# First products of a two-stage feed-forward kernel as seven block products over pairs of token blocks

## The chip, the cores and the metric

The kernel runs on one core of one Trainium2 chip. The metric is the device time of one execution in microseconds (us). PE is TensorE (matrix products), DVE is VectorE, ACT is ScalarE, POOL is GpSimd, SP only issues DMAs.

## The reference

Linear attention (4 batches, 8 heads, 576 tokens, head width 64) with a root-mean-square norm gives x of 2304 tokens by 512. Two feed-forward stages follow:

```
h = x @ w_in                                    # 512 -> 2048
g = maximum(h, 0) + alpha * minimum(h, 0)
x = g @ w_out                                   # 2048 -> 512
P = exp(logits - max), logits = x @ w_gate      # 8 experts; 8 rounds of row and column scaling
for e in range(8):
    out += P[:, e:e+1] * (maximum(x @ w1[e], 0) @ w2[e])    # 512 -> 1024 -> 512
```

## The kernel before, in words

All large products are made to nearly fp32 precision from operands split into a high part (rounded to the type fp32r) and a low part (what is left): each product is three matmuls, high by high, high by low, low by high. x stands transposed in SBUF, split once (`xhi`, `xlo`). The hidden width is cut into ten sets of 1024: two of the first stage (the MLP sets) and one for each expert. The weights of a set fit into SBUF (`whi`, `wlo`). Loops: sets outside, inside them six blocks of 384 tokens, inside them eight chunks of 128 hidden columns.

For each chunk PE makes a first product (`first_product`, twelve matmuls of 384 columns, L715 to L717) into one of three hidden banks of PSUM, and two chunks later the second product of the chunk (L732 to L734): twelve matmuls of 384 columns in an MLP set, nine of 512 for an expert. `one_block` writes this order out. In between, ACT takes the high part of the hidden tile (L403, experts; L398, MLP) and DVE the low part (L589; L529). In an MLP set DVE first makes the leaky activation in two operations (L522 and L525, both read PSUM). At the end of a block DVE adds the sums to `acc` (L603 for experts).

Weights are loaded and split once for each set: SP loads chunks into a ring of four, ACT makes the high part (L349) when PE has read a chunk for the last time, POOL the low part (L310). PE stands in loops over blocks and sets.

Attention comes first, in 16 turns (a batch and a pair of heads each) over PE, ACT and DVE; the first three first products of block 0 stand between its last steps. Its last copies are the high part of x on ACT (L380) and the low part on DVE (L508).

```
def one_block(first, second, after_first=None, after_second=None):
    for i in range(FT + LAG):
        if i < FT:
            first(i)
```

## Time and profile before

| | |
|---|---|
| median of 3 runs | 2113.61 us (2113.57 to 2119.0) |
| span of the profiled execution | 2114.2 us |
| PE busy | 2093.3 us, 11080 matmuls |
| DVE, ACT, POOL busy | 582.7, 409.9, 224.1 us |
| bytes moved by DMA | 61.17 MB |

The span runs from the first to the last instruction on the core. The profile prints no device time of its own for this execution; its span is 0.6 us over the median of the runs. A matmul's record lasts longer than the distance to the next one, since matmuls overlap, so what a matmul costs is read from start to start.

### The profile page before, as it was taken

The page shows a single profiled execution, that of the slowest core. Times are in us where ns is not written, and L with a number is a line of the kernel's source. Part 1 is how long each engine was busy: PE and PEld are TensorE (multiplying, and loading weights), DVE is VectorE, ACT ScalarE, POOL GpSimd, SP SyncE. Part 2 cuts the span into 40 slices and gives each one's busy share as a digit, 9 for nine tenths or more (in the row PEclk, how much of TensorE's full clock was granted, in tenths as well). Part 3 has the DMA queues.
Part 4 walks back from the last instruction along what each step waited for, and adds up shares of the span by engine and source line. Part 5 has one row for each costly group of instructions (what it writes and reads, how often), then busy time and mean ns, then how long its engine had stood idle before and what let it go on. Part 6 is the DMA issues. An engine that isn't in the chain of part 4 may idle for free.

```text
span 2114.2 us, 28921 instructions
## 1 busy us (share of the span) xinstructions
PE 2093.3 (99%) x11080; PEld 1937.1 (92%) x11080; DVE 582.7 (28%) x1022; ACT 409.9 (19%) x750; POOL 224.1 (11%) x126
## 2 busy tenths in 40 slices
PE   7999999999999999999999999999999999999999
PEld 7899999999999999999989999999999989999998
DVE  5844444442512121121211212122121211212121
ACT  6721132123111211121121112111211121111111
POOL 3100031014000300120020003000300030012000
PEclk9999999999999999999999999999999999999999
...
DMA packets 67079, 61.17 MB, mean 29 GB/s; under 512 B 4320, under 2 KB 54512, under 8 KB 67056
## 3 DMA queue, kind: packets, MB, share of 16 engines
...
q10 hardware_dynamic: 720, 0.03, 0.0%
...
## 4 chain that ended last, share of the span: by engine, by line
PE 95%; DVE 2%; ACT 1%; issue 1%; DMA 0%; DVEq 0%; SPq 0%; ACTq 0%
PE ps L733 16%; PE ps L715 16%; PE ps L734 16%; PE ps L717 16%; PE ps L716 16%; PE ps L732 16%; DVE ssq L497 1%; DVE xlo L508 1%; ACT xhi L380 0%; PE ps L788 0%; DVE xs L502 0%; DVE kvd L491 0%; DMA acc<-in_v 0%; PE ps L677 0%; PE ps L797 0%
## 5 line engine op out<-in xcount | busy, mean ns | idle before, releaser
L715 PE MATMUL ps<-xhi,whi 128*128 (+1 forms) x1920 | 645.5, 336 | 0.0
L717 PE MATMUL ps<-xhi,wlo 128*128 (+1 forms) x1920 | 645.2, 336 | 0.0
L716 PE MATMUL ps<-xlo,whi 128*128 (+1 forms) x1920 | 643.5, 335 | 0.0
L589 DVE SCALAR_TENSOR_TENSOR hlo<-ps,hhi 128x384 fp32r<-128x384 f32 x384 | 214.2, 558 | 1076.1 <-ACT hhi L403 1076.1
L734 PE MATMUL ps<-whi,hlo 128*128 128x512 f32 x1152 | 453.8, 394 | 0.0
L733 PE MATMUL ps<-wlo,hhi 128*128 128x512 f32 x1152 | 453.3, 393 | 0.0
L732 PE MATMUL ps<-whi,hhi 128*128 128x512 f32 x1152 | 448.6, 389 | 0.0
L403 ACT ACTIVATE hhi<-ps 128x384 fp32r<-128x384 f32 x384 | 189.1, 492 | 1328.7 <-PE ps L717 1328.7
L715 PEld LDWEIGHTS ps<-xhi,whi 128*128 128x128 f32 x1920 | 360.6, 188 | 12.7 <-issue 0.2
L716 PEld LDWEIGHTS ps<-xlo,whi 128*128 128x128 f32 x1920 | 360.4, 188 | 12.2
L717 PEld LDWEIGHTS ps<-xhi,wlo 128*128 128x128 f32 x1920 | 360.2, 188 | 0.0
L310 POOL TENSOR_TENSOR wlo<-raw,whi 128x1024 fp32r<-128x1024 f32 x80 | 192.1, 2417 | 1513.9 <-ACT whi L349 1513.9
L734 PEld LDWEIGHTS ps<-whi,hlo 128*128 128x128 f32 x1152 | 216.0, 188 | 45.9
L733 PEld LDWEIGHTS ps<-wlo,hhi 128*128 128x128 f32 x1152 | 216.0, 188 | 38.7
L732 PEld LDWEIGHTS ps<-whi,hhi 128*128 128x128 f32 x1152 | 216.5, 188 | 37.3
L603 DVE SCALAR_TENSOR_TENSOR acc<-ps,gate,acc 128x512 f32 x126 | 88.3, 751 | 169.1 <-PE ps L734 169.1
L732 PE MATMUL ps<-hhi,whi 128*128 128x384 f32 x384 | 128.5, 335 | 1.9 <-DVE xlo L508 1.4
L734 PE MATMUL ps<-hhi,wlo 128*128 128x384 f32 x384 | 128.3, 334 | 0.0
L733 PE MATMUL ps<-hlo,whi 128*128 128x384 f32 x384 | 128.3, 334 | 0.0
L398 ACT ACTIVATE hhi<-act 128x384 fp32r<-128x384 f32 x96 | 50.6, 527 | 268.6 <-DVE act L525 268.6
L522 DVE TENSOR_SCALAR neg<-ps,alphaT 128x384 f32<-128x384 f32 x96 | 59.1, 616 | 152.0 <-PE ps L717 152.0
L349 ACT ACTIVATE whi<-raw 128x1024 fp32r<-128x1024 f32 x76 | 79.8, 1055 | 19.6 <-PE ps L734 18.2
...
## 6 DMA issues: line engine op xcount, KB each, us to landing
raw<-in_moe_w SPq DMA_DIRECT2D x128, 256.0 KB, 2.8
...
gcol<-in_g_norm ACTq DMA_DIRECT2D x2, 0.2 KB, 4.3
```

The source lines that it names most:

```text
L310: nc.gpsimd.tensor_tensor(wlo[:, f, :], raw[:, f % RAW, :], whi[:, f, :].bitcast(F32), ALU.subtract).then_inc(w_lo, 1)
L349: nc.scalar.activation(whi[:, f, :], raw[:, f % RAW, :], ACT.Copy).then_inc(w_hi, 1)
L403: nc.scalar.activation(hhi[:, f % HRING, :], hbank[f % HRING][:, 0:TOK], ACT.Relu).then_inc(h_hi, 1)
L522: nc.vector.tensor_scalar(neg[:, :], h, 0.0, alphaT[:, a:a + 1], ALU.min, ALU.mult)\
L589: nc.vector.scalar_tensor_tensor(hlo[:, f % HRING, :], hbank[f % HRING][:, 0:TOK], 0.0, hhi[:, f % HRING, :].bitcast(F32), ALU.max, ALU.su ...
L603: done = nc.vector.scalar_tensor_tensor(dst, ybank[t][:, :], share, dst, ALU.mult, ALU.add)
L715: nc.tensor.matmul(dst, ahi, bhi, start=i == 0, stop=False)
L716: nc.tensor.matmul(dst, ahi, blo, start=False, stop=False)
L717: last = nc.tensor.matmul(dst, alo, bhi, start=False, stop=i == len(pairs) - 1)
L732: nc.tensor.matmul(dst, ahi, bhi, start=f == 0, stop=False)
L733: nc.tensor.matmul(dst, ahi, blo, start=False, stop=False)
L734: return nc.tensor.matmul(dst, alo, bhi, start=False, stop=f == FT - 1)
```

## The change

Tokens are taken in three pairs of blocks of 384. For a pair and a chunk of 128 + 128 hidden columns (columns f and f + 512 of a set) the first product is a product of two 2 by 2 block matrices: token blocks by halves of the 512 inputs, and halves of the inputs by the two column groups. Instead of eight block products it takes seven (M1 to M7), of sums of blocks. A block product is 2 x 3 = 6 matmuls of 384 columns. A pair, a set and a chunk are a unit: 42 matmuls of 384 columns in first products where four tiles took 48 before. There are 3 x 10 x 4 = 120 units.

The loops are turned round: stage, then pair, then set, then chunk, all unrolled. So the weights of a chunk are loaded, and their sums and parts made, once for each of the three pairs. The pieces:

- SP loads both column groups of both weights for each unit (1 MB), two units ahead.
- POOL makes four weight differences (`differences`), and the low parts of three plain blocks, of the four differences and of the second weights.
- ACT makes the high parts of the same, copies the block products M1, M1+M6 and M5 out of PSUM, and makes the high parts of four hidden tiles.
- DVE adds up three of the four hidden tiles (`block_sum`), applies the leaky activation from SBUF, and makes four low parts.
- For each of the six stages (three pairs by MLP and experts) the seven factors of x are summed and split anew (`first_sums`, `last_sums`, `factor_high`, `factor_low`, 768 elements each). x itself is kept unsplit. The first stage's factors are made after attention has ended (their slots lie over its inputs); the later ones in the last unit of the stage before ("coming").
- Second products all have tokens on the partitions: 36 matmuls of 512 columns in a unit, 6 for each of six token tiles, accumulated over both MLP sets or over an expert's four chunks. The output of the MLP is turned back by 72 fp32 transposes, and the logits are 18 x 4 fp32 products.
- PE's order in unit u: M1, M2, second product of tile 0 of unit u-1, M6, tile 1, M5, tile 2, M7, tile 3, M3, tile 4, M4, tile 5.
- PE waits for the small constants (alpha, w_gate) before attention.
- The order of token columns in x follows attention's tiles, so stores are cut into more pieces.

The diff, cut to its core and moved to the left:

```
+PRODUCTS = 7
+M1, M2, M6, M5, M7, M3, M4 = range(PRODUCTS)
+A11, A12, S2, S1, S3, S4, A22 = range(PRODUCTS)
+B22, B11, B21, T1, T2, T3, T4 = range(PRODUCTS)
+WEIGHT_OF = {M1: B11, M2: B21, M6: T2, M5: T1, M7: T3, M3: B22, M4: T4}
...
-def weight_lo(s, f):
-    pool.wait_ge(w_hi, s * FT + (f + 1))
-    nc.gpsimd.tensor_tensor(wlo[:, f, :], raw[:, f % RAW, :], whi[:, f, :].bitcast(F32),
-                            ALU.subtract).then_inc(w_lo, 1)
+def differences(u):
+    r = raw1[:, u % 2].rearrange("p k c -> p (k c)")
+    b12, b22, b11, b21 = (r[:, j * KW:(j + 1) * KW] for j in range(4))
+    pool.wait_ge(raw1_in[u % 2], 32 * (u // 2 + 1))
+    if u >= 1:
+        pool.wait_ge(t_lo, u)
+    nc.gpsimd.tensor_tensor(tt[:, 0, :], b12, b11, ALU.subtract).then_inc(t_ready, 1)
+    nc.gpsimd.tensor_tensor(tt[:, 2, :], b22, b12, ALU.subtract).then_inc(t_ready, 1)
+    pool.wait_ge(t_ready, 4 * u + 2)
+    nc.gpsimd.tensor_tensor(tt[:, 1, :], b22, tt[:, 0, :], ALU.subtract).then_inc(t_ready, 1)
+    pool.wait_ge(t_ready, 4 * u + 3)
+    nc.gpsimd.tensor_tensor(tt[:, 3, :], b21, tt[:, 1, :], ALU.subtract).then_inc(t_ready, 1)
+def first_low(u):
+    r = raw1[:, u % 2].rearrange("p k c -> p (k c)")
+    pool.wait_ge(b_hi, u + 1)
+    nc.gpsimd.tensor_tensor(w1l[:, u % 2, B22:T1, :].rearrange("p m c -> p (m c)"), r[:, KW:4 * KW],
...
+                            ALU.subtract).then_inc(b_lo, 1)
+    pool.wait_ge(t_hi, u + 1)
+    nc.gpsimd.tensor_tensor(w1l[:, u % 2, T1:, :].rearrange("p m c -> p (m c)"),
...
+                            ALU.subtract).then_inc(t_lo, 1)
+def second_low(u):
+    pool.wait_ge(w2_hi, u + 1)
+    nc.gpsimd.tensor_tensor(w2l[:, u % 2].rearrange("p i d -> p (i d)"),
...
+                            ALU.subtract).then_inc(w2_lo, 1)
+for u in range(1, UNITS):
+    if u + 1 < UNITS:
+        differences(u + 1)
+        first_low(u + 1)
+    second_low(u)
...
+def step(u):
+    coming = starts_stage(u + 1)
+    s = stage_of(u) + 1
+    sc.wait_ge(m_done, PRODUCTS * u + M1 + 1)
+    nc.scalar.activation(m1s[:, :], chain_bank(u), ACT.Copy).then_inc(snap, 1)
...
+    if 1 <= u < UNITS - 1:
+        first_high(u + 1)
+    if coming:
+        factor_high(s, A11)
+        factor_high(s, A12)
+    hidden_high(u, 0, C11)
...
+    sc.wait_ge(m_done, PRODUCTS * u + M6 + 1)
+    nc.scalar.activation(u2s[:, :], chain_bank(u), ACT.Copy).then_inc(snap, 1)
...
+    if 1 <= u < UNITS - 1:
+        sums_high(u + 1)
+    if coming:
+        factor_high(s, S2)
+        factor_high(s, S1)
+    sc.wait_ge(m_done, PRODUCTS * u + M5 + 1)
+    nc.scalar.activation(m5s[:, :], side_bank(u), ACT.Copy).then_inc(snap, 1)
...
+    if u >= 1:
+        second_high(u)
+    hidden_high(u, 1, C22)
...
+    if coming:
+        factor_high(s, S3)
+    hidden_high(u, 2, C12)
...
+    if coming:
+        factor_high(s, S4)
+    hidden_high(u, 3, C21)
...
+    if coming:
+        sc.wait_ge(m_done, PRODUCTS * u + M3 + 1)
+        factor_high(s, A22)
+sc.wait_ge(q_turned, TURNS)
+sc.wait_ge(kv_done, TURNS)
+for i in range(PRODUCTS):
+    factor_high(0, i)
+for u in range(UNITS):
...
+def factor_low(s, i):
...
+    nc.vector.tensor_tensor(xc[:, slot_of(s, i), 1], src, xc[:, slot_of(s, i), 0].bitcast(F32),
+                            ALU.subtract).then_inc(xc_lo, 1)
...
+def leaky(u, n, j, src):
+    nc.vector.tensor_scalar(neg[:, :], src, 0.0, alphaT[:, a:a + 1], ALU.min, ALU.mult)\
+        .then_inc(neg_ready, 1)
+    dve.wait_ge(neg_ready, 4 * u + n + 1)
+    nc.vector.scalar_tensor_tensor(cb[:, j, :], src, 0.0, neg[:, :], ALU.max, ALU.add)\
+        .then_inc(act_ready, 1)
+def hidden_low(u, n, j):
+    src = chain_bank(u) if j == C21 and not mlp(u) else cb[:, j, :]
+    dst, high = hh[:, u % 2, 1, j, :], hh[:, u % 2, 0, j, :].bitcast(F32)
+    dve.wait_ge(h_hi, 4 * u + n + 1)
+    if mlp(u):
+        nc.vector.tensor_tensor(dst, src, high, ALU.subtract).then_inc(h_lo, 1)
+    else:
+        nc.vector.scalar_tensor_tensor(dst, src, 0.0, high, ALU.max, ALU.subtract).then_inc(h_lo, 1)
+def block_sum(u, n, j, product, bank, add, kept):
+    dve.wait_ge(m_done, PRODUCTS * u + product + 1)
+    dve.wait_ge(snap, 3 * u + kept)
+    nc.vector.tensor_tensor(cb[:, j, :], bank, add, ALU.add).then_inc(c_done, 1)
+    if mlp(u):
+        dve.wait_ge(c_done, 3 * u + n + 1)
+        leaky(u, n, j, cb[:, j, :])
...
+def step(u):
+    coming = starts_stage(u + 1)
+    s = stage_of(u) + 1
+    if coming:
+        first_sums(s)
+    if u < UNITS:
+        block_sum(u, 0, C11, M2, side_bank(u), m1s[:, :], 1)
+        hidden_low(u, 0, C11)
+    if coming:
+        factor_low(s, A11)
+        factor_low(s, A12)
...
+    if coming:
+        factor_low(s, S2)
+        factor_low(s, S1)
+        last_sums(s)
...
+    if u < UNITS:
+        block_sum(u, 1, C22, M7, chain_bank(u), m5s[:, :], 3)
+        hidden_low(u, 1, C22)
...
+    if coming:
+        factor_low(s, S3)
+    if u < UNITS:
+        block_sum(u, 2, C12, M3, side_bank(u), u2s[:, :], 2)
+        hidden_low(u, 2, C12)
+    if coming:
+        factor_low(s, S4)
...
+    if u < UNITS:
+        if mlp(u):
+            dve.wait_ge(m_done, PRODUCTS * u + M4 + 1)
+            leaky(u, 3, C21, chain_bank(u))
+        hidden_low(u, 3, C21)
...
+    if coming:
+        factor_low(s, A22)
...
-def one_block(first, second, after_first=None, after_second=None):
-    for i in range(FT + LAG):
-        if i < FT:
-            first(i)
...
-        if i >= LAG:
-            second(i - LAG)
...
+def product(u, i):
+    s = stage_of(u)
+    bank = side_bank(u) if i in (M2, M5, M3) else chain_bank(u)
+    w, xslot = WEIGHT_OF[i], slot_of(s, i)
+    if starts_stage(u):
+        pe.wait_ge(xc_lo, PRODUCTS * s + i + 1)
+    if i == M1:
+        pe.wait_ge(b_lo, u + 1)
+        if u >= 1:
+            pe.wait_ge(c_done, 3 * u)
...
+    elif i == M2:
+        if u >= 1:
+            if mlp(u - 1):
+                pe.wait_ge(act_ready, 4 * u)
+            else:
+                pe.wait_ge(h_lo, 4 * u)
+    elif i == M6:
+        pe.wait_ge(t_lo, u + 1)
+        pe.wait_ge(snap, 3 * u + 1)
+    elif i == M5:
+        pe.wait_ge(c_done, 3 * u + 1)
...
+    elif i == M7:
+        pe.wait_ge(snap, 3 * u + 2)
+    elif i == M3:
+        pe.wait_ge(snap, 3 * u + 3)
+    elif i == M4:
+        pe.wait_ge(c_done, 3 * u + 2)
+    for kt in range(KH):
+        c = slice(kt * P, (kt + 1) * P)
+        wh, wl = w1h[:, u % 2, w, c], w1l[:, u % 2, w, c]
+        xh, xl = xc[:, xslot, 0, kt, :], xc[:, xslot, 1, kt, :]
+        nc.tensor.matmul(bank, wh, xh, start=i in (M1, M2, M5) and kt == 0, stop=False,
...
+    last.then_inc(m_done, 1)
+def second(u, t):
+    j, c = (C11, C12) if t < TB else (C21, C22), slice(t % TB * P, (t % TB + 1) * P)
+    if t == 0:
+        pe.wait_ge(w2_lo, u + 1)
+        pe.wait_ge(h_lo, 4 * u + 3)
+    elif t == TB:
+        pe.wait_ge(h_lo, 4 * u + 4)
+    if opens_sum(u) and u >= 1:
...
+    for i in range(2):
+        hi, lo = hh[:, u % 2, 0, j[i], c], hh[:, u % 2, 1, j[i], c]
+        wh, wl = w2h[:, u % 2, i, :], w2l[:, u % 2, i, :]
+        nc.tensor.matmul(ps[:, t, :], hi, wh, start=opens_sum(u) and i == 0, stop=False)
+        nc.tensor.matmul(ps[:, t, :], hi, wl, start=False, stop=False)
+        last = nc.tensor.matmul(ps[:, t, :], lo, wh, start=False, stop=closes_sum(u) and i == 1)
+    last.then_inc(y_done, 1)
+for u in range(UNITS + 1):
+    for i in range(PRODUCTS):
+        if u < UNITS:
+            product(u, i)
...
+        if u >= 1 and i >= 1:
+            second(u - 1, i - 1)
...
```

The order of DVE in an MLP unit. Before, three operations stand for each hidden tile, the first two reading PSUM (`ps`):

```order
L522 TENSOR_SCALAR neg<-ps,alphaT 128x384
L525 SCALAR_TENSOR_TENSOR act<-ps,neg 128x384
L529 TENSOR_TENSOR hlo<-act,hhi 128x384
```

Now, from M3 on in a unit of an MLP set (`cb` holds the summed hidden tiles in SBUF, `hh` their parts; `u2s` is ACT's copy of M1+M6):

```order
L638 TENSOR_TENSOR cb<-ps,u2s 128x384
L619 TENSOR_SCALAR neg<-cb,alphaT 128x384
L622 SCALAR_TENSOR_TENSOR cb<-cb,neg 128x384
L630 TENSOR_TENSOR hh<-cb,hh 128x384
L619 TENSOR_SCALAR neg<-ps,alphaT 128x384
L622 SCALAR_TENSOR_TENSOR cb<-ps,neg 128x384
L630 TENSOR_TENSOR hh<-cb,hh 128x384
```

These are the tiles C12 and C21; the next unit's M2 waits for the second to last row. C11 and C22 stand ahead of them in the form of the first four rows: of the operations on a hidden tile three of four now read SBUF twice or alone, where one did.

POOL before, at the end of its program, where one such row stands for each chunk of an expert (eight in 200 us):

```order
L310 TENSOR_TENSOR wlo<-raw,whi 128x1024
```

POOL now, for each of the 120 units (`tt` are the differences, `w1l` and `w2l` the low parts):

```order
L361 TENSOR_TENSOR tt<-raw_56 128x256
L362 TENSOR_TENSOR tt<-raw_56 128x256
L364 TENSOR_TENSOR tt<-raw_56,tt 128x256
L366 TENSOR_TENSOR tt<-raw_56,tt 128x256
L371 TENSOR_TENSOR w1l<-raw_56,w1h 128x768
L375 TENSOR_TENSOR w1l<-tt,w1h 128x1024
L382 TENSOR_TENSOR w2l<-raw_57,w2h 128x1024
```

The row of one chunk has become seven rows for two chunks, and they come three times as often.

## Rows read from the trace of the kernel before

**Rows 1.** The page, part 1: busy time of each engine, share, instructions.
```profile
PE 2093.3 (99%) x11080; PEld 1937.1 (92%) x11080; DVE 582.7 (28%) x1022; ACT 409.9 (19%) x750; POOL 224.1 (11%) x126
```

**Rows 2.** The page, part 4: the chain that ended last, shares by engine.
```profile
PE 95%; DVE 2%; ACT 1%; issue 1%; DMA 0%; DVEq 0%; SPq 0%; ACTq 0%
```

**Rows 3.** Busy time by stretch: us, then each engine (x instructions), PEclk, DMA share, GB/s.
```profile
8.00:16.00 8.00, 7.00 (x32) 6.71 (x33) 0.58 (x2) 1.20 (x3) 0.00 (x0) 1.00 1.09 264
300.00:400.00 100.00, 100.00 (x579) 100.00 (x578) 48.41 (x87) 19.42 (x37) 11.82 (x12) 1.00 0.02 5
1200.00:1300.00 100.00, 100.00 (x505) 90.85 (x504) 19.67 (x33) 14.64 (x28) 7.16 (x3) 1.00 0.03 10
```

**Rows 4.** Timeline of PE, an expert block: start us, us, engine, line, operation.
```profile
1301.41 0.33 PE L715 MATMUL ps<-xhi,whi 128*128 x1
...
1302.48 0.33 PE L715 MATMUL ps<-xhi,whi 128*128 x1
...
1303.52 0.39 PE L732 MATMUL ps<-whi,hhi 128*128 128x512 f32 x1
...
1304.91 0.39 PE L732 MATMUL ps<-whi,hhi 128*128 128x512 f32 x1
...
1309.68 0.33 PE L715 MATMUL ps<-xhi,whi 128*128 x1
```

**Rows 5.** Groups by line and form: xcount | busy us, mean ns | idle before.
```profile
L310 POOL TENSOR_TENSOR wlo<-raw,whi 128x1024 fp32r<-128x1024 f32 x80 | 192.1, 2417 | 1513.9 <-ACT whi L349 1513.9
...
L603 DVE SCALAR_TENSOR_TENSOR acc<-ps,gate,acc 128x512 f32 x126 | 88.3, 751 | 169.1 <-PE ps L734 169.1
L349 ACT ACTIVATE whi<-raw 128x1024 fp32r<-128x1024 f32 x76 | 79.8, 1055 | 19.6 <-PE ps L734 18.2 <-DVE xlo L508 1.4
...
L522 DVE TENSOR_SCALAR neg<-ps,alphaT 128x384 f32<-128x384 f32 x96 | 59.1, 616 | 152.0 <-PE ps L717 152.0
...
L525 DVE SCALAR_TENSOR_TENSOR act<-ps,neg 128x384 f32<-128x384 f32 x96 | 53.6, 558 | 3.3
L398 ACT ACTIVATE hhi<-act 128x384 fp32r<-128x384 f32 x96 | 50.6, 527 | 268.6 <-DVE act L525 268.6
...
L317 POOL TENSOR_TENSOR xlo<-acc,xhi 128x384 fp32r<-128x384 f32 x4 | 3.9, 1015 | 0.0
...
L328 POOL TENSOR_TENSOR wgs<-wgraw,wgs 128x32 fp32r<-128x32 f32 x1 | 0.6, 565 | 0.0
...
L639 DVE TENSOR_SCALAR acc<-acc,gate 128x512 f32<-128x512 f32 x3 | 1.3, 484 | 0.0
```

**Rows 6.** Timeline of DVE, first block of the first set.
```profile
96.04 0.56 DVE L529 TENSOR_TENSOR hlo<-act,hhi 128x384 fp32r<-128x384 f32 x1 [0.59 <-ACT hhi L398]
...
100.32 2.29 DVE L529 TENSOR_TENSOR hlo<-act,hhi 128x384 fp32r<-128x384 f32 x1 [0.59 <-ACT hhi L398]
...
104.33 0.96 DVE L529 TENSOR_TENSOR hlo<-act,hhi 128x384 fp32r<-128x384 f32 x1 [0.59 <-ACT hhi L398]
...
107.00 1.15 DVE L529 TENSOR_TENSOR hlo<-act,hhi 128x384 fp32r<-128x384 f32 x1 [0.59 <-ACT hhi L398]
```

**Rows 7.** Timeline of POOL, the same stretch.
```profile
99.79 5.08 POOL L310 TENSOR_TENSOR wlo<-raw,whi 128x1024 fp32r<-128x1024 f32 x2 [48.49 <-ACT whi L349]
```

**Rows 8.** DMA issues of the page: KB each, us to landing (ACT queue).
```profile
wgraw<-in_moe_w_gate ACTq DMA_DIRECT2D x1, 16.0 KB, 8.6
```

**Rows 9.** Timeline of PE, first turn of attention and a late one.
```profile
8.35 2.93 PE L677 MATMUL ps<-acc 96*128 96x128 f32 x12 [3.23 <-DMA acc<-in_v]
...
82.28 1.53 PE L677 MATMUL ps<-acc 96*128 96x128 f32 x12
```

**Rows 10.** Timeline, end of attention: the last x copy, the first second product.
```profile
95.91 1.33 ACT L380 ACTIVATE xhi<-ps,gcol 128x288 fp32r<-128x288 f32 x2
...
98.67 0.45 PE L732 MATMUL ps<-hhi,whi 128*128 128x384 f32 x1 [1.37 <-DVE xlo L508]
```

**Rows 11.** Timeline of PE, its last matmul.
```profile
2110.09 0.39 PE L734 MATMUL ps<-whi,hlo 128*128 128x512 f32 x1
```

More of the change, by code:

```diff
@@ L14 @@
+import math
 from contextlib import ExitStack
@@ L30 @@
 FSET = 1024
-FT = FSET // P
 MLP_SETS = 2
 EXPERTS = 8
-TOK = 384
-BLOCKS = N // TOK
-TT = TOK // P
-LAG = 2
-HRING = 3
-RAW = 4
-SP_ROWS = 96
-SP_T = SEQ // SP_ROWS
-HALF = SEQ // 2
-PAIRS = BATCH * KT
+SETS = MLP_SETS + EXPERTS
+ROWS = 96
+TG = SEQ // ROWS
+HEAD_PAIRS = HEADS // 2
+TURNS = BATCH * HEAD_PAIRS
 ROUNDS = 8
+BLK = 384
+TB = BLK // P
+PAIRS = N // (2 * BLK)
+TILES = 2 * TB
 GT = N // P
+KH = KT // 2
+CHUNKS = 4
+HALF_F = CHUNKS * P
+KW = KH * P
+PRODUCTS = 7
[3 more added lines that the diff above has]
+WEIGHT_OF = {M1: B11, M2: B21, M6: T2, M5: T1, M7: T3, M3: B22, M4: T4}
+XSLOTS = PRODUCTS + 1
+STAGES = 2 * PAIRS
+MLP_UNITS = PAIRS * MLP_SETS * CHUNKS
+UNITS = PAIRS * SETS * CHUNKS
+C11, C12, C21, C22 = range(4)
 def moe_program(nc, q, k, v, g_norm, w_in, w_out, alpha, w_gate, w1, w2, out):
@@ L136, in moe_program @@
+        kv_in = [sem(f"kv_in{i}") for i in range(HEAD_PAIRS)]
         alpha_t = sem("alpha_t")
@@ new lines, in closes_sum, with sums_before, pieces, stores_before @@
+        def closes_sum(u):
+            p, s, c = unit(u)
+            return c == CHUNKS - 1 and s != 0
+        def sums_before(u):
+            return sum(closes_sum(w) for w in range(u))
+        def pieces(p, t):
+            at, end, found = (TILES * p + t) * P, (TILES * p + t + 1) * P, []
+            while at < end:
+                found.append((at, min(ROWS - at % ROWS, end - at)))
+                at += found[-1][1]
+            return found
+        def stores_before(p, t):
+            return sum(len(pieces(i // TILES, i % TILES)) for i in range(TILES * p + t))
@@ L281, in _ @@
+            for u in range(2, UNITS):
+                load_weights(u)
+                p, s, c = unit(u)
+                if p and s == MLP_SETS and c == 2:
+                    store(p - 1)
+            store(PAIRS - 1)
+            sp.wait_ge(out_done, 16 * stores_before(PAIRS, 0))
         @block.gpsimd
@@ new lines, in _, with factor_high @@
+            for n in range(TURNS + 2):
+                attention(n)
+            def factor_high(s, i):
+                p = pair_of_stage(s)
+                a, b = (slice(2 * BLK * p + o, 2 * BLK * p + o + BLK) for o in (0, BLK))
+                src = {A11: x[:, 0:KH, a], A12: x[:, KH:KT, a], S2: xtb[:, :, :], S1: xta[:, :, :], S3: xtb[:, :, :],
+                       S4: xta[:, :, :], A22: x[:, KH:KT, b]}[i]
+                sums = {S2: 2, S1: 1, S4: 3, S3: 4}.get(i)
+                if sums:
+                    sc.wait_ge(xsum, 4 * s + sums)
+                nc.scalar.activation(xc[:, slot_of(s, i), 0], src, ACT.Copy).then_inc(xc_hi, 1)
@@ new lines, in turn_x2, with logits @@
+            def turn_x2(p, t):
+                pe.wait_ge(y_taken, TILES * p + t + 1)
+                for kt in range(KT):
+                    last = nc.tensor.transpose(ps[:, t, kt * P:(kt + 1) * P], acc[:, t, kt * P:(kt + 1) * P],
+                                               ident[:, :])
+                last.then_inc(y_turned, 1)
+            def logits(p, t):
+                n = TILES * p + t
+                pe.wait_ge(x2_ready, n + 1)
+                for kt in range(KT):
+                    last = nc.tensor.matmul(ps[:, t, 0:EXPERTS], x[:, kt, n * P:(n + 1) * P], wg[:, kt, :],
+                                            start=kt == 0, stop=kt == KT - 1)
+                last.then_inc(logits_done, 1)
```

921 lines of the change are left out of this document (404 added, 517 removed).

## The prediction

> **What bounds the kernel now.** I read the busy times first, then the chain, then the stretches, then PE's timeline. PE is busy 99% of the span [rows 1] and is 95% of the chain that ended last [rows 2]; DVE, ACT and POOL are busy for 28, 19 and 11%. So time is what PE's matmuls cost from start to start. In an MLP set 579 matmuls of 384 columns start in 100 us, 0.1727 us each; in an expert stretch 505 of both widths [rows 3]. PE's timeline splits these: six of 384 columns take 1.07 us right behind 512-column ones (1301.41 to 1302.48) and the next six 1.04; six of 512 take 1.39 behind 384-column ones (1303.52 to 1304.91), and 21 more, to 1309.68, 4.77, or 0.227 each [rows 4]. The rates are the same with POOL and DMAs idle or busy.
>
> As a check, the parts of the span: 12 MLP blocks of 192 matmuls at 0.1727 are 398 us; 48 expert blocks of 33.36 us are 1601; logits and gates some 15; behind PE's last matmul 4 [rows 11]; that leaves 96 for the start, and the first second product begins at 98.67 [rows 10]. The sum below is made against the span of 2114.2 us, 0.6 over the median of the runs.
>
> **The change, part by part.**
>
> *PE's stream.* A unit is M1 and M2 together (2.11), five lone block products (1.07 each) and six second products (1.39 each): 2.11 + 5.35 + 8.34 = 15.8 us. If the surplus behind a change of width went away it would be 42 x 0.1735 + 36 x 0.227 = 15.5 [rows 3, 4]; since all groups are now of six, I keep 15.8. 120 units are 1896 us where first and second products took 1999: **-103 us**, with -139 as the other end. This is the gain of the seven products (720 matmuls fewer) and of the wider second products in the MLP (864 of 512 for 1152 of 384).
>
> *The start.* PE first waits for w_gate, whose load is issued at 2.6 us and lands 8.6 us later [rows 8]; before, the first turn's products began at 8.35 [rows 9]. That is 4 to 5 us late, of which an attention without the low part of x gives most back (ACT copies x once, and the last x copy no longer stands behind 36 matmuls [rows 10]). I take x complete at 94. Only then DVE makes 4 sums and 7 low parts of 768 elements. No row has one; with a pointer operand 384 elements take 0.616 us and 512 take 0.751, so 128 elements cost 0.135, and 0.558 for 384 gives 0.96 for 768 [rows 5]. Eleven are 10.6 us and DVE is in order, so unit 0's M5 waits until 105.8 (for the sum of C11), M7 follows, and the chain of C22, C12, C21 (below) lets unit 1's M2 start at 114.8. PE is mostly idle from 94 on, and after the idle start its matmuls took double (twelve in 2.93 us at 8.35, in 1.53 later [rows 9]), which I read as the lower of its clock's two levels, though the granted clock's column says 1.00 there too [rows 3]; 2 us for that: **M2 of unit 1 at 117**, where 96 + 15.8 + a little would be the free case.
>
> *MLP units.* DVE has 15 operations where 12 were, and what they read matters. The low part L529 (two inputs in SBUF) took 0.56 us at 96.04, and 2.29, 0.96 and 1.15 while POOL's low part of the weights ran [rows 6, 7]. The first two of these ended at 102.61 and 105.29, each 0.42 us behind the end of a POOL operation (two of them fill 99.79 to 104.87, the first ending at about 102.2): DVE waited for the one that was running and got in ahead of the next. POOL was busy 11% [rows 1]; now each unit has four differences (0.85, between 0.565 for 32 elements and 1.015 for 384), 1.85 for 768 elements and twice 2.4 for 1024 [rows 5], about 10 us of 15.8, and ten DVE operations read SBUF alone or twice.
>
> In the unit's time from the start of M2: M7 is done at 8.6. ACT reaches the high parts in the order of its queue (copy, 0.53, or 1.06 for 1024 elements [rows 5]), so POOL works on the differences' low part from 6.5 to 8.9, the second weights' to 11.3, the next differences to about 15. DVE: sum of C22 to 9.15; min part, held by POOL, to 11.7; max part, behind a difference, to 12.75; ACT 13.3; low part 13.85; sum of C12 14.35, min 14.8, max behind a difference 15.8, ACT 16.3, low part 16.85; C21 min 17.5 (PSUM), max 18.05. M2 of the next unit waits for it: 18.1 against 15.8. Without POOL's holds the same chain takes 6.5 us from 8.6 to 15.1, and nothing is lost. If the min part (one SBUF input; no row shows it beside POOL) is not held, M2 comes at 17.0. So 1.2 to 2.4, up to 3 with ties that fall badly; I take 2.2, since that operation runs at 0.484 us for 512 elements from SBUF against 0.616 for 384 from PSUM [rows 5], so it reads SBUF in another way. 20 units: **+44**. M1 is not held, since C12's sum comes before.
>
> The Trainium skill (SBUF — State Buffer, Who interferes with whom) says that a VectorE operation with two SBUF inputs contends with a GpSimd operation that reads SBUF, and so does a fast-mode `tensor_scalar`; whoever starts first keeps the shared pair and the other fully blocks. The trace agrees on the first half in three rows [rows 6, 7]; by the second half the loss is 2.3 a unit, without it 1.2, 24 us less.
>
> *Stage changes.* Three of the MLP units (7, 15, 23) also hold DVE's 11 operations of 768 elements, all with two SBUF inputs. The same walk gives M2 at 27.5: 11.7 late, **+35**. In the two expert ones (55, 87) C22's sum comes at about 17 and holds M4: 6.2 each, **+12**.
>
> *Expert units.* Counted from M1's start, C21's low part is ready at 15.7 for an M2 at 16.8, and at 16.1 where four sums of 0.751 [rows 5] are taken: nothing lost. Rounds of gates: +3.
>
> *Turning x.* 18 tiles with four fp32 transposes (0.11 each, from twelve fp32 matmuls in 1.53 [rows 9]) and four fp32 products of two passes: 0.45 + 0.9, 24 us, part of it inside DVE's waits, whose own waits for `y_taken` fill that up again: **+24**. PE's clock after stage changes: +6.
>
> *Hidden.* 120 MB of weights over 2 ms is 60 GB/s where 264 were reached at the start [rows 3]; ACT has some 7 us of work in a unit. Unrolling: a loop's edge lies in the even stretch from 1304.91 to 1309.68 [rows 4], so there is nothing to gain. The skill (Runtime: NRT & Kernel Launch, Instruction fetch mechanics) says a taken branch outside the fetched window costs a stall; the rows show none.
>
> **Sum.** 117 + 118 units x 15.8 (1864) + the last unit with its second products and tail 14.7 + 8.3 + 4.1 = 2008; with +44 +35 +12 +3 +24 +6 it is 2132. I forecast **2130 us**, 0.8% over. The gain of 103 us is there in the experts and is given back in the MLP sets.
>
> **Rivals.**
> 1. *PE bounds it everywhere* (the other side). DVE gets in between POOL's operations early enough, and PE never waits within stages. 2132 - 44 - 23 of the 35 = 2065; with the smaller surplus 2030. For: DVE and ACT have room on average, and no PE wait is seen in the MLP now. Against: three rows of holds. It decides by whether C21's max part ends before 15.7 us of unit time; there is 0.6 us of room. Chance 0.3.
> 2. *The waits cool PE.* If the clock falls at each MLP wait and M2 and the first second product run at half, it is 2.5 us more on the same chain, 23 times: 2190. For: the double durations at the start [rows 9]. Against: these waits are about 2 us. Chance 0.15.
> 3. *Small groups cost more than they show*: PE now passes some 14 waits a unit, and 0.3 us a unit for those that come just in time gives 2132 + 36 = 2168. For: such a start costs a first matmul 0.45 instead of 0.33 [rows 10]. Against: in expert units nothing comes just in time. Chance 0.1.
> My forecast's case, 2095 to 2165, has 0.45.
>
> **The numbers.** A difference of 0.3% (6 us) is what a measurement of this kernel can tell. Faster takes the first rival and a fifth of my own case's lower side: 0.37. Same: 0.12. Slower: 0.51. The range leaves out the ends of both rivals: 2040 to 2190.
>
> **What would show it.** Right: in expert stretches 78 matmuls in 15.8 us and no PE idle; in MLP stretches 18 us a unit, PE idle before M2 with DVE's max part as releaser; DVE operations that read SBUF lasting up to 2.8 us beside POOL; POOL near 60% busy; 27 us at units 7, 15 and 23. Wrong: PE 99% busy in the MLP (rival 1), matmuls of double distance behind waits (rival 2), or more than 16 us a unit in the experts (rival 3).

## The result, and the profile after

The changed kernel takes 2111.92 us (median of 18 runs, 2109.43 to 2113.16), the kernel before 2114.86 (median of 18 runs, 2113.14 to 2119.0). The ratio is 0.9981, interval 0.9974 to 0.9988: 0.2% faster, certain in its sign and inside the 0.3% that the forecast called no change. The forecast was 2130 us and slower. The profiled execution has a span of 2110.5 us; the terms below are counted against it.

The page of the changed kernel, busy times and the chain's shares (before: [rows 1, 2]):

```profile
PE 2015.2 (95%) x10204; PEld 1805.3 (86%) x10204; DVE 1030.1 (49%) x1413; ACT 834.1 (40%) x1390; POOL 1229.0 (58%) x858
```

```profile
PE 84%; DVE 11%; ACT 2%; issue 2%; DMA 0%; ACTq 0%
```

PE has 876 matmuls fewer and is idle for 95 us of the span where it was for 21. DVE, 2% of the chain before, is 11% of it. The sum of what PE waits for names the place (us in total, times, longest):

```profile
PE ps L870 <- DVE cb L622: 39.1, 22, 3.0
PE ps L870 <- DVE cb L638: 24.1, 6, 5.7
PE ps L775 <- DMA wg<-in_moe_w_gate: 9.6, 1, 9.6
```

L622 is the max part of the leaky activation, L638 the sum of a hidden tile, L870 the first matmul of a block product. The stretches show that this is a matter of the MLP sets (the columns are those of [rows 3]; the first line is MLP, the second experts, the third lies in a stage change):

```profile
120.00:380.00 260.00, 232.95 (x1139) 205.19 (x1138) 170.71 (x219) 89.58 (x153) 145.92 (x97) 0.97 0.18 56
700.00:800.00 100.00, 100.00 (x501) 89.81 (x500) 43.32 (x65) 40.09 (x65) 63.90 (x44) 1.00 0.21 64
240.00:244.00 4.00, 4.00 (x11) 3.57 (x12) 3.19 (x5) 1.26 (x2) 0.82 (x1) 0.50 0.07 20
```

In experts PE is busy all the time. A unit there, from the start of one M2 to the next, takes 15.64 us in PE's timeline, to 0.01 us the same in all the regular ones. PE's rows for a lone block product (six matmuls of 384 columns), a second product (six of 512) and the next block product:

```profile
704.17 0.33 PE L870 MATMUL ps<-xc,w1h 128*128 128x384 f32 x1
...
705.21 0.39 PE L893 MATMUL ps<-w2h,hh 128*128 128x512 f32 x1
...
706.60 0.33 PE L870 MATMUL ps<-xc,w1h 128*128 128x384 f32 x1
```

In MLP sets a regular unit takes 17.72, three of the fifteen (units 6, 12 and 20) 18.34, units 7, 15 and 23 take 27.08. The rows of units 5 and 6 tell the first two apart: the granted clock is 1.00 in one and 0.91 in the other, where PE's matmuls stand 0.32 apart instead of 0.17 for a part of the unit.

```profile
185.44:203.15 17.71, 15.93 (x78) 14.02 (x78) 11.68 (x15) 5.97 (x11) 10.36 (x7) 1.00 0.20 59
203.15:221.50 18.35, 17.50 (x78) 15.30 (x78) 10.57 (x15) 6.08 (x11) 10.37 (x7) 0.91 0.19 58
```

One regular MLP unit at the full clock shows why it takes 17.72. DVE, then POOL, then PE (start, duration, engine, line):

```profile
176.37 0.56 DVE L638 TENSOR_TENSOR cb<-ps,m5s 128x384 f32<-128x384 f32 x1 [3.15 <-PE ps L873]
176.96 2.06 DVE L619 TENSOR_SCALAR neg<-cb,alphaT 128x384 f32<-128x384 f32 x1
179.05 0.98 DVE L622 SCALAR_TENSOR_TENSOR cb<-cb,neg 128x384 f32<-128x384 f32 x1
180.62 0.56 DVE L630 TENSOR_TENSOR hh<-cb,hh 128x384 fp32r<-128x384 f32 x1 [0.59 <-ACT hh L480]
181.10 0.55 DVE L638 TENSOR_TENSOR cb<-ps,u2s 128x384 f32<-128x384 f32 x1
181.68 0.42 DVE L619 TENSOR_SCALAR neg<-cb,alphaT 128x384 f32<-128x384 f32 x1
182.14 0.98 DVE L622 SCALAR_TENSOR_TENSOR cb<-cb,neg 128x384 f32<-128x384 f32 x1
183.71 0.56 DVE L630 TENSOR_TENSOR hh<-cb,hh 128x384 fp32r<-128x384 f32 x1 [0.59 <-ACT hh L480]
184.18 0.61 DVE L619 TENSOR_SCALAR neg<-ps,alphaT 128x384 f32<-128x384 f32 x1
184.83 0.56 DVE L622 SCALAR_TENSOR_TENSOR cb<-ps,neg 128x384 f32<-128x384 f32 x1
```

```profile
176.39 2.41 POOL L382 TENSOR_TENSOR w2l<-raw,w2h 128x1024 fp32r<-128x1024 f32 x1
178.75 0.87 POOL L361 TENSOR_TENSOR tt<-raw 128x256 f32<-128x256 f32 x1
179.58 1.05 POOL L362 TENSOR_TENSOR tt<-raw 128x256 f32<-128x256 f32 x1
180.71 1.07 POOL L364 TENSOR_TENSOR tt<-raw,tt 128x256 f32<-128x256 f32 x1
```

```profile
183.29 0.34 PE L873 MATMUL ps<-xc,w1l 128*128 128x384 f32 x1
185.44 0.44 PE L870 MATMUL ps<-xc,w1h 128*128 128x384 f32 x1 [1.81 <-DVE cb L622]
```

The min part (L619) takes 0.42 us at 181.68 and 2.06 at 176.96, where POOL's low part of the second weights had begun 0.6 us before it: it ends 0.22 us behind POOL's operation. Then the max part meets a difference and takes 0.98 instead of 0.56. Two more hidden tiles stand in the queue, and the next M2 begins 0.05 us after the last max part. Over the whole kernel (xcount, busy us, mean ns, idle before):

```profile
L632 DVE SCALAR_TENSOR_TENSOR hh<-cb,hh 128x384 fp32r<-128x384 f32 x288 | 284.3, 987 | 173.5 <-ACT hh L486 173.5
L619 DVE TENSOR_SCALAR neg<-cb,alphaT 128x384 f32<-128x384 f32 x72 | 85.0, 1181 | 2.6
L622 DVE SCALAR_TENSOR_TENSOR cb<-cb,neg 128x384 f32<-128x384 f32 x72 | 57.3, 796 | 2.5
L619 DVE TENSOR_SCALAR neg<-ps,alphaT 128x384 f32<-128x384 f32 x24 | 14.7, 611 | 0.0
L622 DVE SCALAR_TENSOR_TENSOR cb<-ps,neg 128x384 f32<-128x384 f32 x24 | 13.4, 557 | 0.8
```

The two operations that read PSUM stand at their own price, those that read SBUF are held, in the experts too (L632), where PE loses nothing by it.

### The profile page after: what moved, and what is told of

The parts are those of the page before. It is cut to its first block, busy times and chain, and to the rows that moved or that the text cites. A ratio compares the mean times of both kernels' runs of the same rounds, so it can differ in the third digit from the quotient of the medians.

```text
span 2110.5 us, 25714 instructions
## 1 busy us (share of the span) xinstructions
PE 2015.2 (95%) x10204; PEld 1805.3 (86%) x10204; DVE 1030.1 (49%) x1413; ACT 834.1 (40%) x1390; POOL 1229.0 (58%) x858
## 4 chain that ended last, share of the span: by engine, by line
PE 84%; DVE 11%; ACT 2%; issue 2%; DMA 0%; ACTq 0%
PE ps L895 14%; PE ps L894 14%; PE ps L893 14%; PE ps L870 13%; PE ps L872 13%; PE ps L873 12%; DVE neg L619 3%; DVE cb L622 3%; DVE xc L612 2%; DVE cb L638 1%; ACT hh L480 1%; PE ps L794 1%; PE ps L804 1%; DVE hh L630 1%; PE ps L909 1%
## 5 line engine op out<-in xcount | busy, mean ns | idle before, releaser
L870 PE MATMUL ps<-xc,w1h 128*128 128x384 f32 x1680 | 574.0, 342 | 70.6 <-DVE cb L622 39.1
L895 PE MATMUL ps<-w2h,hh 128*128 128x512 f32 x1440 | 576.7, 400 | 0.0
L894 PE MATMUL ps<-w2l,hh 128*128 128x512 f32 x1440 | 574.3, 399 | 0.0
L872 PE MATMUL ps<-xc,w1h 128*128 128x384 f32 x1680 | 571.9, 340 | 0.0
L873 PE MATMUL ps<-xc,w1l 128*128 128x384 f32 x1680 | 567.9, 338 | 0.0
L893 PE MATMUL ps<-w2h,hh 128*128 128x512 f32 x1440 | 566.1, 393 | 0.0
L375 POOL TENSOR_TENSOR w1l<-tt,w1h 128x1024 fp32r<-128x1024 f32 x120 | 292.3, 2436 | 257.5 <-ACT w1h L467 257.4
L870 PEld LDWEIGHTS ps<-xc,w1h 128*128 128x128 f32 x1680 | 320.6, 191 | 112.1 <-DVE cb L622 36.6
L632 DVE SCALAR_TENSOR_TENSOR hh<-cb,hh 128x384 fp32r<-128x384 f32 x288 | 284.3, 987 | 173.5 <-ACT hh L486 173.5
L872 PEld LDWEIGHTS ps<-xc,w1h 128*128 128x128 f32 x1680 | 320.9, 191 | 32.8
L895 PEld LDWEIGHTS ps<-w2h,hh 128*128 128x128 f32 x1440 | 273.3, 190 | 58.7
L873 PEld LDWEIGHTS ps<-xc,w1l 128*128 128x128 f32 x1680 | 320.3, 191 | 0.0
L382 POOL TENSOR_TENSOR w2l<-raw,w2h 128x1024 fp32r<-128x1024 f32 x120 | 291.7, 2431 | 26.2 <-ACT w2h L472 23.0
L893 PEld LDWEIGHTS ps<-w2h,hh 128*128 128x128 f32 x1440 | 273.9, 190 | 34.9
L638 DVE TENSOR_TENSOR cb<-ps,m5s 128x384 f32<-128x384 f32 x120 | 66.8, 557 | 468.1 <-PE ps L873 468.1
L638 DVE TENSOR_TENSOR cb<-ps,m1s 128x384 f32<-128x384 f32 x120 | 66.9, 557 | 193.7 <-PE ps L873 193.7
```

What stands on the lines that cost most here:

```text
L375: nc.gpsimd.tensor_tensor(w1l[:, u % 2, T1:, :].rearrange("p m c -> p (m c)"), tt[:, :, :].rearrange("p m c -> p (m c)"), w1h[:, u % 2, T1 ...
L382: nc.gpsimd.tensor_tensor(w2l[:, u % 2].rearrange("p i d -> p (i d)"), raw2[:, u % 2].rearrange("p i d -> p (i d)"), w2h[:, u % 2].rearran ...
L632: nc.vector.scalar_tensor_tensor(dst, src, 0.0, high, ALU.max, ALU.subtract).then_inc(h_lo, 1)
L638: nc.vector.tensor_tensor(cb[:, j, :], bank, add, ALU.add).then_inc(c_done, 1)
L870: nc.tensor.matmul(bank, wh, xh, start=i in (M1, M2, M5) and kt == 0, stop=False, skip_group_check=True)
L872: nc.tensor.matmul(bank, wh, xl, start=False, stop=False, skip_group_check=True)
```

## The terms of the sum against the trace

| term | forecast | in the trace |
|---|---|---|
| M2 of unit 1 | 117 | 112.67 |
| 118 units in PE's stream | 15.8 each, 1864 | 15.64 each, 1845.5 |
| last unit, second products, tail | 27.1 | 27.0 |
| 20 MLP units, DVE's chain | +44 | +45.3 |
| units 7, 15, 23 | +35 | +34.3 (27.08 each) |
| units 55, 87 | +12 | +10.2 (20.73 each) |
| gates | +3 | +2.8 |
| turning x (units 8, 9, 16, 17, 24, 25), clock behind stage changes | +24, +6 | +32.6 |
| sum | 2132 | 2110.3 |

The forecast's error of 22 us is 19 in the price of a unit and 4 in the start; the other terms nearly cancel. The 45.3 of the MLP units are not all DVE's chain: 20 units at 2.08 are 41.5, and the other 3.8 stand in units 1, 6, 12 and 20, at a lower granted clock (0.84 in unit 1, 0.91 in unit 6). Where the time went: a unit's work took 16.68 us in the experts before (two blocks of 33.36, a quarter of the chunks of each), so 96 expert units give 100 us at 15.64. The 24 MLP units would give some 22 more (16.58 each before, 96 matmuls at 0.1727 [rows 3]). The 23 units from M2 of unit 1 to M2 of unit 24 take 461.1 us, 101 more than 23 x 15.64. That, the stage changes in the experts, the rest of the turning of x and a later end hand back nearly all of the gain.

## The experiments

Theory A (the forecast's): PE's stream would give its gain everywhere; in the MLP sets DVE's chain from M7 to the next M2 is too long because POOL's long operations hold DVE where it reads SBUF. Rival B: the chain is too long by itself, POOL or not. Rival C: PE itself is slower with small groups, by changes of width and waits. Ratios are to runs of the kernel before on the same chip, "under the change" is the quotient of two such ratios; times in us.

### POOL's low parts in pieces

```
-nc.gpsimd.tensor_tensor(w2l[:, u % 2]..., raw2..., w2h..., ALU.subtract)   # 128x1024
+for c in range(0, n, 256):
+    last = nc.gpsimd.tensor_tensor(dst[:, c:c + 256], src[:, c:c + 256], high[:, c:c + 256].bitcast(F32), ALU.subtract)
```

The same for the two low parts of the first weights (768 and 1024).

> POOL makes its low parts in pieces of 256 columns instead of 768 and 1024; nothing else moves, POOL's total rises by about 1.5 us a unit. Theory (DVE operations with SBUF inputs are held for the POOL operation that runs): the longest hold falls from 2.4 to 0.85 us, an MLP unit goes from 17.7 to about 16.5 us, the longest duration of the min part from 2.6 to under 1.4, stage changes get shorter too, and the whole is 20 to 35 us faster than the changed kernel. Rival (the length of DVE's own chain and its round trips to ACT bound the MLP unit, POOL plays no part): 17.7 us a unit as before and no change. Both: an expert unit stays at 15.64.

Measured: 2084.88, ratio 0.9862 (0.9845 to 0.9878), 1.2% under the change. POOL does more work (1425.3 us busy for 1229.0), and the kernel is faster. Its min and max part, in the groups of DVE:

```profile
L622 DVE TENSOR_SCALAR neg<-cb,alphaT 128x384 f32<-128x384 f32 x72 | 45.2, 628 | 2.6
L625 DVE SCALAR_TENSOR_TENSOR cb<-cb,neg 128x384 f32<-128x384 f32 x72 | 68.6, 953 | 2.5
```

The min part falls from 1181 to 628 ns, the max part rises from 796 to 953, since there is now nearly always a short POOL operation to wait for. The longest min part is 1.00 (2.58 before). The MLP unit takes 17.06, not the 16.5 that I expected of it; the rest of the gain came at stage changes (24.9 to 25.1 for 27.08 in the MLP; in the experts 18.3 for 20.7, of which the unit behind gives 1.6 back) and in the units behind them, where x is turned (unit 16 takes 23.8 for 26.8). None of the regular units is at the lower clock. So the length of a POOL operation matters. The expected total was met partly by other terms.

### The second weights' low part made twice

```
 def second_low(u):
     pool.wait_ge(w2_hi, u + 1)
+    nc.gpsimd.tensor_tensor(w2l..., raw2..., w2h..., ALU.subtract).then_inc(made_once, 1)
+    pool.wait_ge(made_once, u + 1)
     nc.gpsimd.tensor_tensor(w2l..., raw2..., w2h..., ALU.subtract).then_inc(w2_lo, 1)
```

> POOL makes the low part of the second weights twice in each unit, the same result, 2.4 us more of an operation that reads SBUF. Theory of the holds: the first two operations of C22's chain are held longer, an MLP unit goes from 17.7 to 19 or more (20 units: +25 to +45 us in all with the stage changes), while an expert unit, whose chain has more than 1 us of room, stays at 15.64. Rival (DVE's chain alone): no change in either, since POOL's own queue has 5 us of room in a unit.

Measured: 2179.76, ratio 1.0309 (1.0292 to 1.0327). MLP units 20.5, expert units 15.64 as before, though POOL is busy for 70%. The loss of 68 us is larger than the 25 to 45 expected: one more operation of 2.4 us costs 2.8 in each MLP unit. PE's first matmul of an M2, then DVE's max part of C22 in the same unit:

```profile
194.15 0.69 PE L876 MATMUL ps<-xc,w1h 128*128 128x384 f32 x1 [2.36 <-DVE cb L628]
...
206.01 2.65 DVE L628 SCALAR_TENSOR_TENSOR cb<-cb,neg 128x384 f32<-128x384 f32 x1
```

In C22's chain the added operation holds the max part: it takes 2.65 for the 0.98 of a regular unit at the full clock, and the low part behind it 1.12 for 0.56, while the min part is shorter (1.10 for 2.05). That is 1.3 of the 2.8. The other 1.5 come ahead of it, on PE: behind a wait of 2.36 us, where it was 1.8, the granted clock is 0.59 in the four microseconds from 194.15, the matmuls of M2 stand 0.32 apart, and M6 starts 4.0 to 4.1 us behind M2 instead of 2.5. Every regular MLP unit is like that (granted clock 0.92). So POOL's operation does lengthen the chain, but about half of what the run adds goes by the clock.

### The sum of C12 ahead of the low part of C22

```
 block_sum(u, 1, C22, M7, chain_bank(u), m5s[:, :], 3)
+if mlp(u):
...
+    block_sum(u, 2, C12, M3, side_bank(u), u2s[:, :], 2)
 hidden_low(u, 1, C22)
...
+if mlp(u):
...
+    leaky(u, 3, C21, chain_bank(u))
...
 hidden_low(u, 2, C12)
```

No operation is taken away; DVE only no longer stands idle for ACT's high part (0.59 us, twice, in the rows above) and makes the low parts behind what M2 waits for.

> In MLP units DVE makes the sum and activation of C12 before the low part of C22, and the activation of C21 before the low part of C12, so that it doesn't stand idle for ACT's high part in between. If DVE's queue from M7 to C21's activation is what M2 waits for, two idle times of 0.56 us and one low part of 0.48 leave that chain: 1.0 to 1.5 us less in each MLP unit (16.4 instead of 17.7), 20 to 30 us in all. If PE's waits come from elsewhere: no change. Expert units 15.64.

Measured: 2076.92, ratio 0.9821 (0.9804 to 0.9837), the largest gain of one edit with complete output: 1.6% under the change. MLP units take 16.56, the MLP stage changes 24.1 to 24.6, expert units 15.64. The whole gains 35 us for the 20 to 30 expected: the 15 regular units give 17 as forecast, the rest comes at stage changes (8), ahead of and in unit 1 (5), and since no regular unit is at the lower clock any more (2). The min part is held as much as it was (1262 ns on average for 1181), 2.04 in this unit, but less stands behind it:

```profile
201.72 0.56 DVE L638 TENSOR_TENSOR cb<-ps,m5s 128x384 f32<-128x384 f32 x1 [3.16 <-PE ps L878]
202.32 2.04 DVE L619 TENSOR_SCALAR neg<-cb,alphaT 128x384 f32<-128x384 f32 x1
204.40 0.98 DVE L622 SCALAR_TENSOR_TENSOR cb<-cb,neg 128x384 f32<-128x384 f32 x1
...
206.46 0.97 DVE L622 SCALAR_TENSOR_TENSOR cb<-cb,neg 128x384 f32<-128x384 f32 x1
207.35 1.09 DVE L630 TENSOR_TENSOR hh<-cb,hh 128x384 fp32r<-128x384 f32 x1
208.37 0.61 DVE L619 TENSOR_SCALAR neg<-ps,alphaT 128x384 f32<-128x384 f32 x1
```

### POOL's long operations away

```
 def first_low(u):
-    ... 768 and 1024 columns
+    ... [:, 0:32] from unit 2 on
 def second_low(u):
-    ... 1024 columns
+    ... [:, 0:32] from unit 2 on
```

> The changed kernel, but from unit 2 on POOL makes only 32 columns of each of its three low parts of weights (the rest of each low part is left out: old values stand there), in the same places of its order, so that its operations of 1.85 and 2.4 us become about 0.57 us each. PE, DVE and ACT keep all their instructions. If DVE's chain is too long only because POOL's long operations hold it, MLP units take 15.64 to 15.9 us, stage changes 20 to 23 us, and the whole 2050 to 2060 us. If the chain of three PSUM and SBUF operations behind M7 is too long by itself, the units stay above 16.4 us and the whole above 2075 us.

Measured: 2042.06, ratio 0.9657 (0.964 to 0.9673). MLP units take 15.67 to 15.78, MLP stage changes 20.94, expert ones 16.2. The same 1413 DVE operations in the same order:

```profile
L623 DVE TENSOR_SCALAR neg<-cb,alphaT 128x384 f32<-128x384 f32 x72 | 33.4, 464 | 2.6
L626 DVE SCALAR_TENSOR_TENSOR cb<-cb,neg 128x384 f32<-128x384 f32 x72 | 50.3, 699 | 2.5
```

POOL's short operations take 0.26 to 0.28, not the 0.57 of the expectation. This is the run that tells A from B: the chain fits into the unit as soon as POOL's operations are short, though with no room to spare: the 256-column differences still hold one max part, and C21's ends 15.6 us behind the start of M2. Rival B falls for regular units. At MLP stage changes it holds in part: 5.3 of the 11.4 us are left without the holds. The total is lower than I expected by 8 us, because the stage changes in the experts nearly vanish too.

### The min part on ACT

```
-nc.vector.tensor_scalar(neg[:, :], src, 0.0, alphaT[:, a:a + 1], ALU.min, ALU.mult)
-nc.vector.scalar_tensor_tensor(cb[:, j, :], src, 0.0, neg[:, :], ALU.max, ALU.add)
...
+nc.scalar.activation(neg[:, n % 2], src, ACT.Relu, scale=-1.0)
...
+nc.vector.scalar_tensor_tensor(cb[:, j, :], neg[:, n % 2], alphaT[:, a:a + 1], src, ALU.mult, ALU.add)
```

Here `alphaT` holds 1 - alpha.

> The changed kernel with the min part moved from DVE to ACT (Relu of the negated tile, 0.53 us), DVE makes the activation in one operation with two SBUF inputs. If the min part read from SBUF is what POOL holds (1.18 us on average, up to 2.58), the chain loses 0.6 us and the hold: M2 to M2 in MLP units 16.6 to 17.1 us, 2085 to 2095 us. If the hold moves on to the operation behind it, whose two SBUF inputs meet the same POOL operation a little earlier, only the operation's own time is saved and ACT's takes its place: 17.5 us and 2108 us.

Measured: 2083.27, ratio 0.9847 (0.9834 to 0.9861); MLP units 16.4, stage changes 26.8, both times a little under what was expected. The one operation that is left is held, but less than the two were together (1181 + 796 ns):

```profile
L632 DVE SCALAR_TENSOR_TENSOR cb<-neg,alphaT,cb 128x384 f32<-128x384 f32 x72 | 73.6, 1023 | 47.9 <-ACT neg L483 47.9
```

So the hold moved on only in part; with ACT's 0.53 us and two handovers between, most of POOL's operation had passed. For C22 the operation starts 9.9 us behind the start of M2 and POOL's low part of the second weights runs from 8.3 to 10.7; it takes 1.25 where the one on C21, from PSUM, takes 0.61.

### Alpha behind attention

```
-pe.wait_ge(small_in, 64)                    # ahead of attention
-nc.tensor.transpose(ps[:, 7, 0:n], alpha_rows, ...)
 for n in range(TURNS + 2):
     attention(n)
+    if n == TURNS:
+        pe.wait_ge(small_in, 64)
...
+        nc.tensor.transpose(ps[:, 7, 0:a], alpha_rows, ...)
```

PE's wait for ACT's copy of alpha goes too. ACT makes the copy behind attention and waits for the constants at its third turn.

> PE turns alpha round behind attention instead of ahead of it, so it and ACT no longer wait at the start for the small constants (PE waited until 9.6 us). If the start hangs on that wait, everything comes 1.3 us or more earlier: 2109 to 2111 us against 2111.9. If attention is held by the loads of q, k and v anyway, nothing changes. In either case the units keep their 17.7 and 15.64 us.

Measured: 2107.03, ratio 0.9962 (0.9949 to 0.9976), 0.2% under the change; M2 of unit 1 comes at 106.23 for 112.67. I had expected 2109 to 2111; the medians are 4.9 us apart and the profiled spans (2104.0 and 2110.5) 6.5. PE's first rows in the changed kernel, then in this one:

```profile
9.56 0.26 PE L775 MATMUL ps<-ident,xta 16*128 16x16 f32 x1 [9.56 <-DMA wg<-in_moe_w_gate]
11.43 1.22 PE L786 MATMUL ps<-ident,qkv 96*128 96x96 f32 x6 [1.62 <-ACT alphaT L443]
```

```profile
4.65 0.37 PE L784 MATMUL ps<-ident,qkv 96*128 96x96 f32 x1
7.62 2.93 PE L792 MATMUL ps<-qkv,qkv 96*128 96x128 f32 x12 [2.60 <-DMA qkv<-in_v]
```

Attention's first transpose stands at 4.65 instead of 11.43, 6.8 us earlier, and nearly all of it arrives behind attention: M2 of unit 1 comes 6.4 us earlier. So the wait was nearly a full loss.

### Second products of two tiles together, and a cut the other way

In the changed kernel:

```
-if u >= 1 and i >= 1:
-    second(u - 1, i - 1)
+if u >= 1:
+    for t in {M2: (0, 1), M5: (2, 3), M3: (4,), M4: (5,)}.get(i, ()):
+        second(u - 1, t)
```

> PE makes the second products of tiles 0 and 1 together, and of 2 and 3, so that a unit has four changes of width back and forth instead of six; same matmuls. If the surplus over 42 x 0.1733 + 36 x 0.227 (15.44) hangs on changes of width, an expert unit falls from 15.64 to about 15.57, 6 us in all; if it hangs on the 512-column matmuls in runs, 15.64 stays. MLP units: no change or up to 0.5 us either way, since M7 comes up to 0.1 us later and C12 and C21 earlier or later with the tiles.

Measured: 2148.58, ratio 1.0167 (1.015 to 1.0184). Three of four expert units take 15.64 as before, the one that closes an expert 15.73 to 15.77. Twelve of 512 columns in one piece take 2.761, 0.017 less than twice 1.389, but the twelve of 384 behind them take 2.106, where those behind six of 512 take 2.084: the surplus moves and the unit stays. The MLP units alternate between 18.1, as expected, and 19.66, which I had not expected. It is the clock: PE now waits 2.17 us ahead of each M2, and in the longer units the granted clock is 0.91. Two units that follow each other:

```profile
133.47:151.58 18.11, 15.94 (x79) 14.07 (x79) 10.65 (x15) 5.98 (x11) 10.35 (x7) 1.00 0.20 58
151.58:171.24 19.66, 17.48 (x78) 15.17 (x79) 10.66 (x15) 5.97 (x11) 10.33 (x7) 0.91 0.19 55
```

In the kernel before, in the expert blocks that stand in loops:

```
-first_product(i)          # twelve matmuls of 384
-expert_second(i - 2)      # nine of 512
+half(i, 0)                # six of 384
+tile(i - 2, 0); tile(i - 2, 1)    # six of 512
+half(i, 1)                # six of 384
+tile(i - 2, 2)            # three of 512
```

> The kernel before, with the order of PE alone changed in the 46 expert blocks that stand in loops: the twelve first products of a chunk are cut into two groups of six, and two tiles (six matmuls of 512 columns) of the second product stand between them, the third tile behind them. Nothing else changes. In the kernel before, twelve of 384 columns behind 512-column ones take 2.105 us and twelve alone 2.08; in the changed kernel a lone six takes 1.046. If the 0.025 to 0.03 us comes with every change to 384 columns, as the forecast's 1.07 had it, each block gets six to eight more of them: 46 x 7 x 0.025 = 8 us, 2122 us, and a six takes 1.066. If it does not hang on the change of width, a six takes 1.04 to 1.046 and the whole stays at 2112 to 2115 us.

Measured: 2117.94, ratio 1.0019 (1.0009 to 1.0029); the profiled spans are 2114.6 and 2114.2. PE's timeline of this kernel:

```profile
1300.18 0.33 PE L777 MATMUL ps<-xhi,whi 128*128 x1
...
1301.24 0.39 PE L732 MATMUL ps<-whi,hhi 128*128 128x512 f32 x1
...
1302.63 0.33 PE L777 MATMUL ps<-xhi,whi 128*128 x1
...
1303.67 0.39 PE L732 MATMUL ps<-whi,hhi 128*128 128x512 f32 x1
```

Over all these blocks the first six of a chunk, behind three matmuls of 512 columns, takes 1.062 and the second, behind six, 1.044; together they are the 2.105 that twelve in one piece took [rows 4]. Both stand behind a change of width, and only one has a surplus. Cutting the twelve in two adds none to the 384-column side; if each change of width cost 0.025 to 0.03, it would have. On the other side nine of 512 took 2.081 and now take 1.389 + 0.699, 2.088, some 2 us over all blocks; the rest of the 3.9 us between the medians shows in no row. Rival C falls for the changes of width, and with it the step of the forecast that carried 1.07 to every lone six. Of its waits a part stays: the lower clock in some MLP units.

### All together

Pieces on POOL, the sums first and alpha behind attention:

> Short low parts on POOL, the sum of C12 ahead of the low part of C22, and alpha behind attention, together. If the MLP units' whole surplus over 15.64 us is DVE's chain between M7 and the next M2, the two cuts (0.66 and 1.16 us a unit alone) add up until that chain is off the path: a unit takes 15.7 to 16.0 us, 2050 to 2060 us in all. If what is left in the unit of 16.56 us (the reordered kernel) is another cost of the MLP units, the second cut brings nothing: 16.5 us and 2072 to 2077 us.

Measured: 2054.1, ratio 0.9714 (0.9701 to 0.9728). MLP units 15.80, so the two cuts do add up until the chain is nearly off the path: C21's max part still ends 15.73 us behind the start of M2, and 0.16 us a unit are left.

The same with the min part on ACT:

> The three cuts together and the min part on ACT. If DVE's chain is already off the path in the kernel with the three, this changes nothing beside it (within 3 us) or loses up to 5 us by waits between the engines. If there is some chain left (over 15.9 us a unit), 3 to 8 us less than the kernel with the three: 2045 to 2055 us.

Measured: 2041.94, ratio 0.9653 (0.964 to 0.9666), 3.5% under the kernel before and the fastest of the kernels whose output is complete. MLP units take 15.64, the experts' figure; MLP stage changes 20.3. The medians of the two are 12 us apart, more than the 3 to 8 expected, the profiled spans (2047.5 and 2041.0) only 6.5. The profiled execution of the kernel with three edits was its fastest by 4.5 us. Of the 6.5, the 15 regular MLP units give 1.9 and the three MLP stage changes (22.5 to 22.7 in the kernel with three edits) 6.9; the start is 1.5 later and unit 1 is 1.5 longer. Its busy times:

```profile
PE 1995.1 (98%) x10204; PEld 1793.8 (88%) x10204; DVE 881.1 (43%) x1317; ACT 883.3 (43%) x1486; POOL 1413.6 (69%) x1818
```

## Why the prediction was right or wrong

**The unit in PE's stream: the step that failed.** I took 2.11 for M1 and M2 and 1.07 for each lone block product, from the first six of a twelve behind 512-column matmuls, and named 15.5 as the other end. In the trace after, in the regular expert units, a lone six takes 1.044, M1 and M2 2.084, six of 512 1.389. 2.084 + 5 x 1.044 + 6 x 1.389 is 15.64. The 0.16 us a unit are 19 us in 118 units, and these alone turn 2130 into 2111: the sign hung on a surplus of 0.03 us read once. The cut kernel shows that it does not come per group. It goes with what stands ahead: behind six matmuls of 512 columns there is none (a six takes 1.044, a twelve 2.084), behind three 0.018, behind nine or twelve 0.022. In the changed kernel all groups stand behind six, or behind another of 384 columns. Why it goes so was not found; unrolling is not it, since in the first two expert blocks before, which stand outside loops, a twelve already takes the 2.105.

**The start.** The wait for w_gate was seen, but its price, 4 to 5 us with most of it given back by attention, was wrong: undoing it brings M2 of unit 1 forward by 6.4 us and the medians by 4.9. The start was better than forecast all the same (112.67 for 117), because attention without x's low part is shorter still; DVE began the sums at 90.27, where I had put x at 94. The eleven operations took 11.0 us for 10.6.

**MLP units: the mechanism right, the size nearly.** 17.72 for a forecast 18.0 to 18.1. The 45 us for 44 agree by some luck: 41.5 are the chain, 3.8 the clock, which this term did not have. By the unit's own walk the steps stand where they were put: sum of C22 from 8.6, min part held to 11.3 (11.7), max part to 12.3 (12.75), C12's max part to 15.4 (15.8), C21's to 17.65 (18.05). The reservation (is a min part with one SBUF input held at all?) is settled by three runs: beside POOL's long operations it takes 1181 ns on average, beside pieces 628, beside hardly any 464. The Trainium skill (SBUF — State Buffer, Who interferes with whom) has fast-mode `tensor_scalar` among what contends with a GpSimd operation; the rows of L619 agree, from SBUF, and those from PSUM at 611 ns stay free.

**Stage changes: right.** 27.08 for 27.5; 5.1 us late in the experts for 6.2. With the 32-column operations on POOL an MLP stage change is 5.3 us over a unit and an expert one 0.5.

**x turning and the clock: 32.6 for 30.** How this divides between PE's work, its waits and the lower clock behind the stage changes (0.50 in the window from 240) was not separated.

**The rivals.** The first (PE bounds everywhere) is not this kernel, but it is, outside the stage changes, the kernel with the three edits and the min part on ACT. (The 0.37 for faster doesn't come out of its own words: a fifth of 0.45 gives 0.39, a fifth of half of it 0.345. Nothing else hangs on it.) The second (waits cool PE) held in part. Behind 5.74 us of waiting the granted clock is 0.50, the lower of its two levels, from 240 to 244, and the matmuls stand 0.32 apart:

```profile
239.84 0.69 PE L870 MATMUL ps<-xc,w1h 128*128 128x384 f32 x1 [5.74 <-DVE cb L638]
```

Of the 15 regular MLP units, most of them with 1.8 us of waiting, 12 have matmuls at the usual distance of 0.17 throughout, and three are 0.62 longer at a granted clock of 0.91. With 2.17 us of waiting (second products of two tiles together) about every second unit is 1.56 longer, and with 2.36 (the low part made twice) every one has a stretch at the lower clock (0.92 over the unit). So this rival was wrong for this kernel, but not by much. The third falls by the experts' 15.64: a unit costs less than the forecast's own 15.8, not 0.3 more.
